# Attention, gated unit and channel mixer on one core: the order of the first units, a halved column cast, an earlier input quarter and a split spatial turn

### What does this kernel compute?

```python
scores = scale * np.matmul(q, k.transpose(0, 1, 3, 2))
scores = np.where(keep, scores + bias, -1000000000.0)
a = np.exp(scores - np.max(scores, axis=-1, keepdims=True))
a = a / (np.sum(a, axis=-1, keepdims=True) + 1e-09)
x = np.matmul(a, v)                       # heads joined to 512 columns
h = np.maximum(x @ w_in, 0.0)
u, v = (h[..., :d_ff // 2], h[..., d_ff // 2:])
v_n = (v - mu) / np.sqrt(var + 1e-06)
v_s = np.einsum('ts,bsd->btd', w_spatial, v_n) + b_spatial[None, :, None]
x = (u * v_s) @ w_out
u = x + (x.transpose(0, 2, 1) @ U @ V).transpose(0, 2, 1)
out = u + np.maximum(u @ w_ch1, 0.0) @ w_ch2
```

### What does the change do?

On TensorE, the scores of unit 2 are issued ahead of the transposes of tile 1's queries and keys, which go behind unit 0. The first four quarters of tile 0's input product go behind unit 3 (ahead of the last transposes of tile 2) and into units 5, 7 and 9, where they were in units 5, 7, 8 and 9. The columns of tile 0 are cast in two halves: the half of the first two pairs after two value products, by `x_half_hi` and `x_half_lo`, and the third value product waits for that. ScalarE takes the exponentials of unit 0 ahead of the copies of tile 0's second half, and the copy of tile 1's queries moves into unit 0. GpSimd makes the last four heads' bias in two parts, from the first two heads, instead of in one part from the first four. At the first tile of the token product, VectorE turns the second half of the next tile's spatial rows one unit later than the first, and ScalarE's cast of it moves one place too.

```diff
--- before.py
+++ after.py
@@ -54,6 +54,7 @@
 HELD = B - 1, NT - 1, 3
 PAIRED = (ALONE + NP) // NP
 FOUR = 7
+QUARTERS = {5: 1, 7: 2, 9: 3}
 WARM = 5
 FIRST_TURN = 5
 CHUNK = 1024
@@ -340,7 +341,7 @@
             probsT pT_ready av
             d_values d_xT_hi d_xT_lo d_eps_added d_inverse_ready d_step d_biased d_exp d_normal d_transposed d_pT d_av
             piece_hi chunk_hi chunk_split u_split v4_hi v4_split
-            xT_hi xT_lo uv v_done u_relu v_relu stats_ready meanvar_ready var_ready rstd_ready normed
+            x_half_hi x_half_lo xT_hi xT_lo uv v_done u_relu v_relu stats_ready meanvar_ready var_ready rstd_ready normed
             gv_hi gv_split wsp_turned wspT_hi wspT_lo mixed gate gate_transposed gT_hi gT_lo
             x2_sum x2_hi x2_split low_rank mix_hi mix_split h_ps u_ready
             u_blocks u_moved u_turned uT_hi uT_lo h1_ps hT_hi hT_lo h2 y_done y_ready""".split()}
@@ -575,10 +576,11 @@
             pool.iota(col[:, :], pattern=[[1, S]], base=0, channel_multiplier=0,
                       allow_small_or_imprecise_dtypes=True).then_inc(s["iota_ready"], 1)
             load_chunk(0)
-            pool.wait_ge(s["bias_all"], 1)
-            pool.tensor_scalar(bias[:, NP:H, :].rearrange("p h c -> p (h c)"),
-                               bias[:, 0:NP, :].rearrange("p h c -> p (h c)"), 2.0 ** -NP, None,
-                               ALU.mult).then_inc(s["bias_late"], 1)
+            pool.wait_ge(s["bias_set"], 1)
+            for done in (4, 6):
+                pool.tensor_scalar(bias[:, done:done + 2, :].rearrange("p h c -> p (h c)"),
+                                   bias[:, 0:2, :].rearrange("p h c -> p (h c)"), 2.0 ** -done, None,
+                                   ALU.mult).then_inc(s["bias_late"], 1)
             pool.wait_ge(s["chunk_loaded0"], 16)
             load_chunk(1)
             for n in range(ready["out"]):
@@ -681,8 +683,15 @@
             def x_hi(tile):
 
                 wait(act, "av", (tile + 1) * NP)
-                act.activation(xT[0][:, :, tile % NT * P:(tile % NT + 1) * P],
-                               x_ps(tile).rearrange("p (c n) -> p c n", c=CM), ACT.Copy).then_inc(s["xT_hi"], 1)
+                c = slice(0 if tile else CM // 2, CM)
+                act.activation(xT[0][:, c, tile % NT * P:(tile % NT + 1) * P],
+                               x_ps(tile).rearrange("p (c n) -> p c n", c=CM)[:, c, :],
+                               ACT.Copy).then_inc(s["xT_hi"], 1)
+
+            def x_half_hi():
+                wait(act, "av", NP // 2)
+                act.activation(xT[0][:, 0:CM // 2, 0:P], x_ps(0)[:, 0:CM // 2 * P].rearrange("p (c n) -> p c n", n=P),
+                               ACT.Copy).then_inc(s["x_half_hi"], 1)
 
             def exps(k):
                 if k > LAST:
@@ -809,7 +818,7 @@
             def every():
                 set_half(1, 0)
                 set_half(1, 1)
-                act.wait_ge(s["bias_late"], 1)
+                act.wait_ge(s["bias_late"], 2)
                 all_patches()
                 for tile in (1, 2):
                     set_first(tile, 0, q_d_turned[:, :, tile * P:(tile + 1) * P])
@@ -836,21 +845,24 @@
                         mix_hi(0, True)
 
             def window():
+                exps(0)
                 set_half(1, 0)
                 set_half(1, 1)
-                exps(0)
                 exps(1)
                 normal_half(0)
-                set_first(1, 0, q_turned[:, 1, :, :])
                 all_patches()
                 for k in range(ALONE):
                     t, q = (k - LAG) // NP, (k - LAG) % NP
                     if t >= 1 and q == 1:
                         gv_hi(0, t - 1)
+                    if k == 3:
+                        x_half_hi()
                     exps(k + 2)
                     normal_half(k + 1)
                     if k in (19, 23):
                         wsp_hi(0, 0, (k - 19) // NP, False)
+                    if k == 0:
+                        set_first(1, 0, q_turned[:, 1, :, :])
                     if k == NP:
                         x_hi(0)
                         set_first(2, 0, q_turned[:, 0, :, :])
@@ -875,11 +887,13 @@
                     normal_half(a + 2)
                     probs_out(a + 1)
                     if t + 1 < NT:
-                        for h in range(2):
+                        for h in range(2 if t else 1):
                             wsp_hi(0, t + 1, h, False)
                     exps(a + 4)
                     if a + 3 <= LAST:
                         normal_half(a + 3)
+                    if t == 0:
+                        wsp_hi(0, 1, 1, False)
                     if a + 2 <= LAST:
                         probs_out(a + 2)
                 x_hi(TILES - 1)
@@ -1010,9 +1024,16 @@
 
             def x_lo(tile):
                 wait(dve, "xT_hi", tile + 1)
-                hi, lo = [w[:, :, tile % NT * P:(tile % NT + 1) * P] for w in xT]
-                dve.tensor_tensor(lo, x_ps(tile).rearrange("p (c n) -> p c n", c=CM), hi,
+                c = slice(0 if tile else CM // 2, CM)
+                hi, lo = [w[:, c, tile % NT * P:(tile % NT + 1) * P] for w in xT]
+                dve.tensor_tensor(lo, x_ps(tile).rearrange("p (c n) -> p c n", c=CM)[:, c, :], hi,
                                   ALU.subtract).then_inc(s["xT_lo"], 1)
+
+            def x_half_lo():
+                dve.wait_ge(s["x_half_hi"], 1)
+                hi, lo = [w[:, 0:CM // 2, 0:P] for w in xT]
+                dve.tensor_tensor(lo, x_ps(0)[:, 0:CM // 2 * P].rearrange("p (c n) -> p c n", n=P), hi,
+                                  ALU.subtract).then_inc(s["x_half_lo"], 1)
 
             def set_bias(tile):
 
@@ -1028,7 +1049,7 @@
                 tile, p = k // NP, k % NP
                 i, w = tile % NT, width(tile % NT)
                 if tile == 0 and p:
-                    dve.wait_ge(s["bias_late" if p > 1 else "bias_all"], 1)
+                    dve.wait_ge(s["bias_late" if p > 1 else "bias_all"], max(p - 1, 1))
                 if p == 0 and tile and i < 3:
                     if tile == 1:
                         dve.wait_ge(s["bias_all"], 3)
@@ -1136,7 +1157,7 @@
                     gv_lo(b, t - 1)
                 normed(b, t)
 
-            def turn_wsp(b, t):
+            def turn_wsp(b, t, hs=(0, 1)):
 
                 if b == 0:
                     dve.wait_ge(s["rows_loaded"], 16 * TURNS * (t + 1))
@@ -1150,7 +1171,7 @@
                         dve.wait_ge(s["mixed"], NT + max(t - 1, 0))
                     elif t > 1:
                         dve.wait_ge(s["mixed"], NT + t - 1)
-                for h in range(2):
+                for h in hs:
                     half = slice(h * HALF, (h + 1) * HALF)
                     dve.transpose(turned_wsp(b, t)[:, half, :].rearrange("p k (r a) -> p a k r", a=TURNS),
                                   wsp_blocks(t if b else 0)[:, :, half, :]).then_inc(s["wsp_turned"], 1)
@@ -1241,7 +1262,7 @@
                 dve.wait_ge(s["iota_ready"], 7)
                 dve.wait_ge(s["bsp_loaded"], 16)
                 dve.wait_ge(s["bias_all"], 3)
-                dve.wait_ge(s["bias_late"], 1)
+                dve.wait_ge(s["bias_late"], 2)
                 for b in range(B):
                     wait(dve, "h_ps", b * NT)
                     apart(dve)
@@ -1308,6 +1329,8 @@
                     t, q = (k - LAG) // NP, (k - LAG) % NP
                     if k == ALONE - 1:
                         statistics(0, NT - 1)
+                    if k == 3:
+                        x_half_lo()
                     unit(k, k == NP + 1)
                     turn_next(k)
                     if 0 <= t < NT - 1 and q == 3:
@@ -1333,9 +1356,11 @@
                     turn_next(a)
                     gate(0, t, False)
                     if t + 1 < NT:
-                        turn_wsp(0, t + 1)
+                        turn_wsp(0, t + 1, (0, 1) if t else (0,))
                     unit(a + 1, True)
                     gT_lo(0, t)
+                    if t == 0:
+                        turn_wsp(0, 1, (1,))
                     turn_next(a + 1)
                     if a + 2 <= LAST:
                         unit(a + 2, True)
@@ -1495,6 +1520,8 @@
                 if k == 0:
                     pe.wait_ge(s["first_set"], 3)
                 wait(pe, "pT_ready", k + 1)
+                if k == NP // 2:
+                    pe.wait_ge(s["x_half_lo"], 1)
                 if k == NP:
                     pe.wait_ge(s["first_set"], 4)
                 if p == 0:
@@ -1651,7 +1678,7 @@
                         t, q = between // NP, between % NP
                         if t == 0:
                             pe.wait_ge(s["chunk_split"], q + 1)
-                        if q == 0:
+                        if q == (t == 0):
                             wait(pe, "xT_lo", t + 1)
                         u_v_piece(0, t, q, False)
                     if k:
@@ -1662,12 +1689,16 @@
                 score(1)
```

(12 more changed lines are left out.)

### What did one profiled run look like?

The page is one execution under the profiler, slowest core; times in us unless marked ns, Lnnn a source line. Parts: engine busy times, 40 slices in busy tenths (PEclk is TensorE's granted clock), DMA queues, the critical chain, the costliest instruction groups (busy, mean ns, idle before and its releaser), DMA issues.

```text
span 531.1 us, 7582 instructions
## 1 busy us (share of the span) xinstructions
PE 517.8 (97%) x2654; PEld 406.9 (77%) x2654; DVE 277.7 (52%) x767; ACT 188.0 (35%) x470; POOL 136.0 (26%) x165
## 2 busy tenths in 40 slices
PE   6899999999999999999999999999999999999996
PEld 4666666677777788888888888888888888888885
DVE  4878898787776458765422564341256522111112
ACT  4777786766666433331420101021010121001010
POOL 6853604122222011381599920000000000000000
PEclk9999999999999999999999999999999999999999
DMA  7887756635743033292133300020000002000002
GB/s 150 196 208 153 144 108 140 138 77 110 135 70 107 12 51 52 34 177 68 39 120 118 120 1 2 0 80 0 0 1 0 1 0 81 0 1 0 1 0 84
DMA packets 72186, 36.89 MB, mean 69 GB/s; under 512 B 57424, under 2 KB 66896, under 8 KB 72144
## 3 DMA queue, kind: packets, MB, share of 16 engines
q1 hardware_dynamic: 51024, 20.10, 18.3%
q0 software_dynamic: 4512, 14.29, 9.5%
q10 hardware_dynamic: 16608, 1.97, 2.8%
HBM read 32.15 MB, written 3.15 MB: 66 GB/s over the span
## 4 chain that ended last, share of the span: by engine, by line
PE 85%; DVE 7%; issue 3%; ACT 2%; DMA 1%; SPq 1%; DVEq 0%; ACTq 0%
PE ps L1458 73%; PE ps L1423 4%; PE ps L1479 3%; PE ps L1507 3%; DVE sc L1041 1%; PE ps L1596 1%; DMA qk_first<-in_q 1%; ACT pr L694 1%; DVE q_turned L983 1%; DVE pr L1056 1%; PE ps L1606 1%; DVE wsp_turned L1155 1%; DVE xT_lo L1014 0%; DVE small L1113 0%; ACT pT L708 0%
## 5 line engine op out<-in xcount | busy, mean ns | idle before, releaser
L1367 DVE SCALAR_TENSOR_TENSOR hT_lo<-ps,hT_hi 128x512 fp32r<-128x512 f32 x48 | 33.2, 692 | 167.5 <-ACT hT_hi L900 167.5
L900 ACT ACTIVATE hT_hi<-ps 128x512 fp32r<-128x512 f32 x48 | 28.7, 598 | 223.2 <-PE ps L1458 223.2
L694 ACT ACTIVATE pr<-sc,small 128x256 f32<-128x256 f32 (+1 forms) x96 | 46.2, 483 | 32.3 <-DVE small L1041 31.4
L1041 DVE CUSTOM_DVE_ANT_0 sc<-ps,bias 128x256 f32<-128x256 f32 (+1 forms) x96 | 35.0, 400 | 12.0 <-PE ps L1479 10.4
L1458 PE MATMUL ps<-win_hi,xT_hi 128*128 128x512 f32 x96 | 39.9, 416 | 0.3 <-issue 0.3
L1210 DVE STREAM_TRANSPOSE ys<-tokens 32x128 f32<-32x128 f32 x128 | 38.6, 302 | 1.8
L1458 PE MATMUL ps<-win_hi,xT_lo 128*128 128x512 f32 x96 | 37.7, 393 | 0.0
L1458 PE MATMUL ps<-win_lo,xT_hi 128*128 128x512 f32 x96 | 37.5, 391 | 0.0
L1458 PE MATMUL ps<-uT_hi,w1a_hi 128*128 128x512 f32 x96 | 37.4, 390 | 0.0
L1458 PE MATMUL ps<-uT_hi,w1a_lo 128*128 128x512 f32 x96 | 37.4, 389 | 0.0
L1458 PE MATMUL ps<-uT_lo,w1a_hi 128*128 128x512 f32 x96 | 37.4, 389 | 0.0
(11 more groups left out here) (161 smaller groups left out, 1112.9 us busy)
## 6 DMA issues: line engine op xcount, KB each, us to landing
w_raw<-in_moe_w_ch POOLq DMA_DIRECT2D x16, 512.0 KB, 4.1
vn<-in_v SPq DMA_DIRECT2D x12, 256.0 KB, 3.3
out<-ys SPq DMA_DIRECT2D x11, 256.0 KB, 2.3
wsp<-in_moe_w_spatial POOLq DMA_DIRECT2D x28, 96.0 KB, 3.5
qk_late<-in_q SPq DMA_DIRECT2D x24, 112.0 KB, 3.6
qk_late<-in_k SPq DMA_DIRECT2D x24, 112.0 KB, 3.6
vp<-in_v SPq DMA_DIRECT2D x10, 224.0 KB, 4.0
w_raw<-in_moe_w_in POOLq DMA_DIRECT2D x4, 512.0 KB, 5.1
```

The lines of the kernel that those rows point to most:

```text
L694: act.activation(pr[:, k % 3, e, 0:w], sc[:, k % 2, e, 0:w], ACT.Exp, bias=nmax[:, k % 2, e:e + 1], scale=-1.0, accum_out=sums[:, k % 3, e ...
L900: act.activation(hT[0][:, n % 2, :], h1_ps(n), ACT.Relu).then_inc(s["hT_hi"], 1)
L1041: dve.tensor_tensor_reduce(out=sc[:, k % 2, e, 0:w], in0=scores_ps(k, e)[:, 0:w], in1=bias[:, 2 * p + e, WINDOW - w:WINDOW], scale=-SCALE, ...
L1367: dve.scalar_tensor_tensor(hT[1][:, n % 2, :], h1_ps(n), 0.0, hT[0][:, n % 2, :], ALU.max, ALU.subtract).then_inc(s["hT_lo"], 1)
```

### How fast was the old version?

| | us |
|---|---|
| median of 3 executions | 534.66 |
| lowest, highest | 534.27, 535.04 |
| the profiled execution's own time | 532.91 |
| its span in the profile | 531.1 |
| TensorE matmul busy | 517.8 (97%) |
| VectorE busy | 277.7 (52%) |
| ScalarE busy | 188.0 (35%) |
| GpSimd busy | 136.0 (26%) |
| mean granted TensorE clock | 1.0 of full |

### What was predicted before the run?

TensorE was taken to bound the kernel from about 34 us; early gaps of 1.57 + 0.09 + 1.25 = 2.9 us, less 0.8 us, gave 2.1, counted as 1.9: 534.66 - 1.9 = 532.8 us, between 531.5 and 534.3 us.

### Faster or slower?

The edit hardly moved the run time (-0.30%).

| | before | after |
|---|---|---|
| median of 11 executions each, us | 534.27 | 532.37 |
| lowest, highest | 532.97, 535.12 | 531.48, 533.43 |
| ratio to before, with its 95% interval | | 0.9970 (0.9959 to 0.9980) |
| the profiled execution's own time | 532.91 | 532.24 |
| its span | 531.1 | 530.2 |

The kernel is 1.9 us faster. The profiled execution of before is faster than all 11 executions behind the median, so the two traces differ by only 0.9 us of span, half of what the medians differ by. That difference matters further down.

What follows compares the result with a forecast made beforehand.

Steps and rivals of the forecast that it cites:

- Time gained ahead of 34 us reaches the end: From about 34 us TensorE bounds the kernel (matmuls 65.13 of 66.00 us), so time gained earlier was to reach the end.
- The sum: TensorE's early gaps, 2.9 us, less 0.8 us gave 2.1 us; 1.9 us counted, as units 4 to 8 hide less.
- the price of the half cast: Third value product waits for copies on ScalarE and VectorE, some 0.4 us each: 0.8 us lost in all.
- The gap of 1.57 us: TensorE's wait for tile 1's queries: 1.57 us gained, with VectorE's chain up to the key copies starting nearly 2 us sooner.
- The gap of 1.25 us from 20 to 26 us: TensorE's idle time there, 0.89 us of it waiting for VectorE's key copy; the quarter behind unit 3 was to fill it.
- The split spatial turn: VectorE's turn of the spatial rows in two parts, put at 0.1 us or less.
- GpSimd's bias: Starting the 2.79 us bias earlier was to bring weight chunks forward by under 1 us, enough for the earlier quarters.
- The way to end slower: ScalarE limits units 5 to 8, about 0.5 us each; 2.8 us lost against 1.9 gained, 535.6 us; chance of slower 0.05.

### Why was the prediction right in sum, and which of its terms were not?

**The main cause: the scores of unit 2 ahead of the turns of tile 1.** With only this new order of the first units put into the kernel before, it took 532.69 us against 534.30 us (ratio 0.9972); with everything of the change but this order it took 534.37 us against 534.21 us (ratio 1.0008). The whole change measured 0.9970. So the order is both enough and needed, and the other parts together add at most what the intervals hide, about 0.1%.

**How the order works.** Before, TensorE idled 1.57 us until tile 1's queries had landed, and unit 2's scores stood behind their turn. The change puts the scores (10.22 us instead of 13.05) and the first transposes of unit 0 into that gap. The prediction named this. It did not name a second effect: at the start TensorE runs at half its rate, and the same four identity products take 1.22 us and, once the rate has risen, 0.61 us. With only two idle products put into the gap of the kernel before, whose results nobody reads, the full rate was there at 11.1 us instead of about 15.5, and the kernel took 533.74 us against 534.30 us (ratio 0.9985, interval 0.9973 to 0.9997). So keeping TensorE busy in that gap is worth some 0.6 to 0.8 us by itself, on the median, with 0.2 to 1.4 us inside the interval. The new order does more than that: with it alone unit 30 started at 106.48 us, with the gap filled at 107.63, though the full rate came later with it. That part is the earlier chain. How the order's 1.6 us split into the two is not shown: the times of the kernel with the filled gap still spread from 531.06 to 534.68 us, and only the profiled execution of a kernel shows when the rate rose.

**"Time gained ahead of 34 us reaches the end": right in the main.** In the two traces the lead is 0.91 us at unit 10 and 0.75 us at unit 30. The split turn, which VectorE does at about 109 us, brings it to 1.19 us at unit 32, and 0.9 us is left at the end of the span. With the new order alone the lead is 1.72 us at unit 10, 1.73 us at unit 32 and 1.3 us at the end. So a lead arrives but for 0.3 to 0.4 us; the common last part of the kernel itself takes 415.5 to 415.9 us from trace to trace.

**The sum was TensorE's gaps ahead of 26 us, less the price of the half cast, rounded down to 1.9 us: the size was right (1.9 us measured), its terms were not, and that they came out at 1.9 us together is in part luck.**

- The gap of 1.57 us was counted whole. It was only cut: TensorE still waits 0.75 us, now for ScalarE's copy of tile 0's second half. VectorE's chain up to the key copies was to start nearly 2 us sooner. Its start does (VectorE takes up unit 2's scores at 11.18 us instead of 14.02), its end does not: VectorE copies tile 1's keys at 15.26 us instead of 15.72, for their turn now stands behind unit 0. The lead of 2.83 us that unit 2's scores have is down to about 1 us at unit 3 (19.93 us instead of 20.98).
- The gap of 1.25 us from 20 to 26 us was counted whole, less 0.8 us for the half cast. The quarter product does fill the wait of 0.89 us for the keys. The two casts take 0.36 and 0.43 us, as expected, and 0.52 us of it shows as a wait of the third value product, and moving a quarter out of unit 8 leaves that unit bare, after which TensorE waits 0.53 us. The prediction guessed at the latter with 0.2 us. Without half cast and early quarter the changed kernel took 531.87 us (ratio to before 0.9962, interval 0.9948 to 0.9977), and unit 10 started at 39.82 us instead of 40.04. The intervals of the two kernels overlap, and two traces with the same instructions up to there differ by 0.74 us at unit 10 (with the split turn alone taken out it started at 40.78 us). So this term is nil as far as these runs can tell, where the sum had 0.45 us.
- The split spatial turn was put at 0.1 us or less. It is worth 0.4 us: the stretch of two units around it takes 7.40 to 7.43 us in four traces without it and 6.98 to 7.02 us in four with it, and a wait of 0.48 us for the low part of the turned gate is gone. The turn takes 1.58 us on VectorE in one piece, just ahead of the bias of the next unit and of that low part. Nothing in the prediction was read from that stretch; it was a guess. The times alone don't show this part (532.72 us with the turn in one piece, 532.37 us split).
- GpSimd's bias was expected to bring the weight chunks forward by under 1 us. It starts 0.69 us sooner, but takes 3.08 us in two parts instead of 2.79 in one, so the second chunk's load is issued at 10.55 us instead of 10.96. No product waits for a chunk in either trace, so nothing shows that this part gives any time; it was not tried alone.
- What made up for the missing parts of the sum is not shown. The pair of traces holds only 0.9 us of the 1.9 us, because the profiled execution of before (532.91 us) is faster than all 11 timed ones behind its median. What its slower executions lose, no trace of that kernel shows. Three candidates were seen at work in other traces: a full rate that comes late (at about 19.5 us in the kernel without the new order; unit 9 started 1.1 us later than before), VectorE operations of one form that last longer (0.74 us at unit 10 between two traces of the same instructions), and a load that lands late (1.0 us between units 9 and 10 in the kernel without the new order).

**The way to end slower did not come.** ScalarE was to hold up TensorE by 0.5 us in each of four units from 5 to 8. The waits exist at 0.5 us each, but only behind units without a product under them, two of them (0.48 and 0.53 us), of which one is there without these parts too. Putting the fourth quarter into unit 8 instead of unit 9 left the time at 532.37 us and moved the wait behind unit 9 (0.49 us).

### What carries over to other kernels?

When an engine waits for a load near the start, put work that feeds the other engines' chain into the gap, and count the lead where the next common wait ends, not where the first instruction moves: 2.8 us at one instruction were 1 us three units later. Filler work for one gap leaves a hole where it was taken from; look at what that hole was hiding before you count it as a gain. And one profiled execution before and one after can differ by half of what the medians differ by, so check whether the profiled time lies inside the timed ones. Two traces of the same instructions differed by 0.74 us after 40 us, so a gain of a few tenths that is read from one pair of traces needs a stretch that repeats in all of them, as the split turn's does.

### What did the runs show of the hardware that was not expected?

- TensorE's change of rate at the start comes at different times in different executions: at about 15.5 us in the trace of before and at about 19.5 us in one with the same order of the first TensorE work, with the same four products at 1.22 us ahead of it and 0.61 to 0.71 us behind it. With two idle products in a gap of under 2 us the full rate was there at 11.1 us in the trace taken. The Trainium skill, "Advanced Engine Details and Errata", section "Clock Domains", says in a footnote that the array's clock is gated to 1.2 GHz when idle; the factor of two in the durations agrees, while the granted clock of these stretches reads 1.00.
- One GpSimd operation of 1024 columns took 2.79 us, the same work in two of 512 columns 3.08 us.
- VectorE operations of one form differ in length: the same one of 128x2 elements took 0.15 us in one trace and 0.40 us in another at the same place (16.4 us), with the same instructions ahead of it, and two copies behind it 0.57 and 0.88 us. What lengthens them is not shown.
